# Asking for the W operands of the fourth and fifth expert group in front of the store of the last x rows

## The edit

Two calls of `load_slot`, for groups 3 and 4, are moved in front of the store of the last x rows, the first load of the second layer's weights and the load of the next x chunk; the loop over groups then asks for W operands from group 5 on. What each call waits for, moves and signals is unchanged.

```diff
             pairs(sp, pair)
+            for q in (3, 4):
+                load_slot(q)
             store_x(PAIRS - 1, 1)
             load_block(1, 0)
 
             for q in range(TOTAL):
                 layer, chunk, c, p = place(q)
-                if 3 <= q + 2 < TOTAL:
+                if 5 <= q + 2 < TOTAL:
                     load_slot(q + 2)
```

## What the kernel has to compute

```python
def _attn_ref(q, k, v, tau):                  # 4 batches, 8 heads, 576 rows, 64 columns
    scores = np.matmul(q, k.transpose(0, 1, 3, 2)) / np.sqrt(q.shape[-1])
    thresh = np.max(scores, axis=-1, keepdims=True) - tau
    scores = np.where(scores >= thresh, scores, -1000000000.0)
    scores = scores - np.max(scores, axis=-1, keepdims=True)
    attn = np.exp(scores)
    attn = attn / (np.sum(attn, axis=-1, keepdims=True) + 1e-09)
    return np.matmul(attn, v)

def _moe_ref(x, w_in, w_out):                 # x 2304x512, w_in 512x2048, w_out 2048x512
    h = x @ w_in
    return (h * np.clip(h + 3.0, 0.0, 6.0) / 6.0) @ w_out

def _moe2_ref(x, w_in, w_out):                # the same shapes, on the first block's result
    h = x @ w_in
    return (h - np.tanh(h)) @ w_out

def reference(**kwargs):
    ...
    x = np.ascontiguousarray(attn_out.transpose(0, 2, 1, 3)).reshape(B * S, H * D)
    x = _moe_ref(x=x, **moe_kwargs)
    return _moe2_ref(x=x, **moe2_kwargs)
```

## Baseline

| | |
|---|---|
| time, median of 3 runs (range) | 1114.37 us (1113.72 to 1114.46) |
| the profiled execution: its own time, its span | 1113.2 us, 1111.4 us |
| granted TensorE clock, mean of the span | 0.998 |
| TensorE matmul busy | 1092.8 us (98%) |
| VectorE, ScalarE, GpSimd busy | 619.0, 560.7, 447.0 us |
| chain that ended last, by engine | TensorE 98%, DMA 1%, SyncE's queue 1% |
| loads of W operands, 1024 KB each: median from issue to landing | 5.3 us |
| DMA, mean over the span | 213 GB/s |

### Profiler output for the unedited kernel

How to read it: one execution, slowest core, us unless ns; L and a number is a source line. 1 busy time by engine, 2 the same in 40 slices (tenths; PEclk the granted TensorE clock), 3 DMA queues, 4 the chain that set the end, 5 groups by cost and what they waited for, 6 DMA issues and landing times.

```text
span 1111.4 us, 21270 instructions
## 1 busy us (share of the span) xinstructions
PE 1092.8 (98%) x7584; PEld 1013.1 (91%) x7584; DVE 619.0 (56%) x1383; ACT 560.7 (50%) x1025; POOL 447.0 (40%) x390
## 2 busy tenths in 40 slices
PE   6999999999998999999999999999999999999998
PEld 5999999999998998889888998889888988898887
DVE  6899999999973433633633545643542543543311
ACT  6888888888872433433443453532432432333322
POOL 4666666666642245254353353322212212222122
PEclk9999999999999999999999999999999999999999
DMA  6554655555466697596597697774565465465261
GB/s 183 198 182 160 207 159 188 181 177 190 137 230 219 243 335 259 181 340 250 202 316 252 229 342 282 261 271 180 191 218 197 173 234 199 154 236 192 85 223 61
DMA packets 82000, 236.63 MB, mean 213 GB/s; under 512 B 7424, under 2 KB 11520, under 8 KB 79872
## 3 DMA queue, kind: packets, MB, share of 16 engines
q1 hardware_dynamic: 81920, 235.56, 60.3%
HBM read 187.83 MB, written 47.71 MB: 212 GB/s over the span
## 4 chain that ended last, share of the span: by engine, by line
PE 98%; DMA 1%; SPq 1%; DVE 0%; issue 0%; ACT 0%
PE h_ps L717 29%; PE y_ps L771 18%; PE y_ps L767 18%; PE turned L683 10%; PE scores L669 8%; PE turned L650 6%; PE h_ps L744 4%; PE turned L678 2%; PE turned L686 2%; PE turned L643 1%; DMA slot<-ws 1%; PE turned L654 1%; DMA consts<-tau_dram 0%; SPq L370 0%; SPq L366 0%; PE turned L652 0%
## 5 line engine op out<-in xcount | busy, mean ns | idle before, releaser
L618 POOL TENSOR_TENSOR g_lo<-g,g_hi 128x512 fp32r<-128x512 f32 (+1 forms) x160 | 187.1, 1191 | 515.3 <-ACT g_hi L981 515.3
L717 PEld LDWEIGHTS h_ps<-x_ops,slot 128*128 128x128 f32 x2688 | 338.9, 191 | 11.5
L717 PE MATMUL h_ps<-x_ops,slot 128*128 128x256 f32 x2688 | 342.1, 282 | 0.0
L1069 DVE SCALAR_TENSOR_TENSOR probs<-probs,thresh,expo 128x576 f32<-128x576 f32 x144 | 147.4, 1023 | 8.6 <-ACT expo L869 1.3
L869 ACT ACTIVATE expo<-probs,neg_max 128x576 f32<-128x576 f32 x144 | 111.9, 777 | 36.4 <-DVE probs L1069 28.5
L683 PE MATMUL turned<-v_nat,probsT 128*128 128x65 f32 x1024 | 128.7, 269 | 0.0
L683 PEld LDWEIGHTS turned<-v_nat,probsT 128*128 128x128 f32 x1024 | 124.4, 192 | 0.2
L767 PE MATMUL y_ps<-g_hi,wout_hi 128*128 128x512 f32 (+1 forms) x320 | 119.4, 373 | 0.0
L767 PE MATMUL y_ps<-g_hi,wout_lo 128*128 128x512 f32 (+1 forms) x320 | 119.4, 373 | 0.0
L767 PE MATMUL y_ps<-g_lo,wout_hi 128*128 128x512 f32 (+1 forms) x320 | 119.0, 372 | 0.0
L1130 DVE TENSOR_TENSOR u<-h_ps,c 128x256 f32<-128x256 f32 x64 | 27.2, 425 | 162.4 <-PE h_ps L717 156.4
(11 more groups left out here) (101 smaller groups left out, 1667.7 us busy)
## 6 DMA issues: line engine op xcount, KB each, us to landing
slot<-ws SPq DMA_DIRECT2D x80, 1024.0 KB, 5.3
slot<-ws SPq DMA_DIRECT2D x64, 768.0 KB, 7.0
ws<-slot SPq DMA_DIRECT2D x16, 1024.0 KB, 4.6
ws<-prep SPq DMA_DIRECT2D x16, 1024.0 KB, 9.8
v_nat<-v_dram SPq DMA_DIRECT2D x16, 520.0 KB, 3.6
w_block<-w_in_dram SPq DMA_DIRECT2D x32, 256.0 KB, 4.7
wout_raw<-w_out_dram SPq DMA_DIRECT2D x32, 256.0 KB, 4.5
q_raw<-qT_dram SPq DMA_DIRECT2D x32, 144.0 KB, 4.1
```

The lines of the kernel that those rows point to most:

```text
L618: pool.tensor_tensor(g_lo[:, q % 2, fi, 0:width], g[:, fi, 0:width], g_hi[:, q % 2, fi, 0:width].bitcast(F32), ALU.subtract).then_inc(g_lo ...
L717: last = pe.matmul(h_ps[:, bank, 0:HALF_T], slot[:, q % 3, wp, a, kb * P:(kb + 1) * P], x_ops[:, b, xp, kb * HALF_T:(kb + 1) * HALF_T], st ...
L1069: dve.scalar_tensor_tensor(p, p, thresh[:, side:side + 1], expo[:], ALU.is_le, ALU.mult).then_inc(masked, 1)
```

## Expected

TensorE, busy 98% of the span, was taken to bound the kernel; 3.67 us of stop plus 1.74 us of slow products gave 5.41, so 1114.37 - 5.41 = 1109.0 us, range 1107.6 to 1111.2.

## On the chip

Run time went down by 0.64%.

| | before | after |
|---|---|---|
| time, median (range, runs) | 1114.05 us (1113.45 to 1114.46, 4) | 1107.14 us (1107.06 to 1107.74, 4) |
| the profiled execution: its own time, its span | 1113.2 us, 1111.4 us | 1107.74 us, 1105.9 us |
| granted TensorE clock, mean of the span | 0.998 | 1.0 |

The ratio on record is 0.9936 (95% interval 0.9923 to 0.9948; the quotient of the two medians is 0.9938): 6.91 us less by the medians, clearly faster. It was forecast as 1109.0 us in 1107.6 to 1111.2; the time lies 0.5 us under the lower end.

A forecast was written before the change was run, and what follows sets the result against it.

The forecast's parts named there:

- this wait was the whole target: Expert stage, before group 3's h: TensorE's one stop there, 3.67 us late (349.75, not 346.08) because W operands had not landed.
- the load was late because SyncE stood at the store of the last x rows: Group 3's load, issued at 341.01 though its slot was free earlier; SyncE stood until 338.55, then issued store, weights, x first.
- the slow products come from the stop: Behind group 3's stop: clock 0.65, next 24 and 24 matmuls 1.74 us slower; without the stop that goes too.
- nothing else would hold TensorE up: Expert stage: store, weights and x chunk issued when they were; group 5's load has slack; everything later moves forward whole.
- 8.7 had been allowed: Group 5's load, issued at 341 and needed about 357: slack even at the 8.7 us that group 3's load took.
- The feared way to a slower time: First wide group: early loads delay x chunk, sums hold it up, about 1117 us; some 25 us slack; slower given 0.02.
- its two terms: At group 3's h and the products behind: 3.67 us of stop and 1.74 us of slow products, both to go.

## Looking back

### Why the direction was right and the size a little too small

**The main cause.** One stop of TensorE was removed, and the clock loss behind it. In front of the h of group 3 (the fourth, counted from 0) TensorE stood still for 3.55 to 4.05 us in the four executions of the kernel before that were traced, because the group's W operands, 1024 KB, were issued at 340.3 to 341.0 and landed 8.6 to 9.1 us later. With the load issued at 333.05 they land at 338.75, that h starts at 346.04 with no wait, and the granted clock, 0.65 (a mix of 1.2 and 2.4 GHz) over the 4.85 us behind the stop in the first trace, is 1.00. The time fell from 1114.05 to 1107.14 us.

**That this wait was the whole target: right.** No wait of TensorE is left in the expert stage. Of the two loads moved, the first did it: with that load alone in front of the store the kernel took 1107.8 us, 0.9938 of before, where the change as made gave 0.9936.

**That the load was late because SyncE stood at the store of the last x rows and then issued the store, the weights and the x loads first: the second half is shown, the first is not enough by itself.** With both loads behind the store, but in front of the two weight and two x transfers, the kernel took 1107.83 us (0.9939), and the load, issued at 338.80, was on its way for 6.4 us. In the kernel before it was issued at 341.01 and took 8.69 us. Putting the four transfers behind the load is enough; leaving the store behind it as well only widens a margin of 0.7 us to 7 us (landing at 338.75, need at 346.04). Whether the four transfers alone, without the stand at the store, would make the load late was not run.

**That the slow products come from the stop: right.** With 32 more products put into the wait, so that TensorE worked nearly through it, and the loads where they were, the clock stayed at 1.00, the next 24 products took 3.14 us, and the kernel took 1112.22 us, 0.17% less than before (interval 0.08 to 0.26%). By the medians the wait without the clock is worth about 1112.2 - 1107.8 = 4.4 us, and the clock about 1114.1 - 1112.2 = 1.9 us (1114.1 is the median of 32 executions of the kernel before on the same occasion). This split is an estimate: in the trace with the added products the load was on its way for 9.41 us, longer than in any of the four traces of before, so that the clock's share may be larger than 1.9 us; why it took longer there is not shown.

**That nothing else would hold TensorE up: right.** The store left at 338.50 (338.55 before). With the load for group 4 still on its way the store took 5.1 us to land and not 2.1, and the load for group 5 took 9.7 us where 8.7 had been allowed; it landed at 351.3, before its need at 357.5. The feared way to a slower time, x data so late that sums hold up the first wide group, was tried harder than the change does it: in the kernel with the loads behind the store the sums waited 2.63 us for x, and TensorE for nothing in the expert stage.

**The step that failed: the sum mixed two executions, and its two terms were too small for an ordinary one.** The forecast took 3.67 us of stop + 1.74 us of slow products = 5.41 us, both read in one profiled execution, from the median of the other executions, 1114.37. The profiled execution had taken 1113.2 us, under the lowest of the three runs (1113.72). Taken from its own time the sum gives 1113.2 - 5.41 = 1107.8 us; the trace after has 1107.74. The two terms are not constants of the kernel: in an execution of 1114.08 us they measured 4.05 and 2.67 us, 6.72 in all. Four traces of the kernel before, us, where excess is the time of the 24 products of the h and the 24 behind them, less the 2.88 + 2.83 us that they need at full clock:

| own time | stop | 24 + 24 products | excess | time less stop and excess | h of group 1 starts |
|---|---|---|---|---|---|
| 1110.84 | 3.55 | 3.13 + 2.83 | 0.25 | 1107.04 | 333.39 |
| 1112.76 | 3.70 | 4.63 + 2.80 | 1.72 | 1107.34 | 333.70 |
| 1113.20 | 3.67 | 4.34 + 3.11 | 1.74 | 1107.79 | 334.13 |
| 1114.08 | 4.05 | 5.49 + 2.89 | 2.67 | 1107.36 | 333.73 |

The start of group 1's h is read from the chain; in the 1113.2 us execution it is the line

```profile
334.13 2.88 PE h_ps L744 x24
```

The time less stop and excess spreads by 0.75 us, the own time by 3.24. What is left when stop and excess are taken away lies, in each of the four, within 0.05 us of the times of the changed kernel (1107.06 to 1107.74). Its spread is that of the start and the attention stage: the last column spreads by 0.74 us, and less that start the four are 773.63 to 773.66 us, where the trace after has 1107.74 - 334.08 = 773.66. So stop, excess and the moment at which the passage to the experts begins account for what these four executions differ by. Both terms of the forecast were right as mechanisms and small as sizes: by 0.4 us the stop, by 0.9 us the slow products, against the trace of the 1114.08 us execution. With 6.72 us in place of 5.41 the sum from 1114.37 gives 1107.65 us, still 0.5 us above the measured median; the start of group 1's h differs by more than that between executions.

**What stays open.** Why the same 1024 KB take 8.6 us in one execution and 9.1 in another, behind the same transfers, was not found. Nor was the 0.7 us between 1107.14 for the change and 1107.8 for its two variants (the first load alone moved, both loads behind the store) found; they ran on different occasions, by their ratios to the kernel before (0.9936, 0.9938, 0.9939) they cannot be told apart, and their traced executions took 1107.74, 1107.64 and 1107.59 us. Four traces do not show what sets the clock loss: in them the excess is roughly larger behind the longer stops, but too few stops were seen to tell its length from other causes.

### What to carry to other kernels

Where one engine issues all transfers in order, look in front of every wait of TensorE for transfers that stand ahead of the late one though nobody needs them for long; moving the late one past them cost TensorE nothing here, and four transfers in front of the load (2.3 us on its way, 2.2 us of issue) cost it about as much as the wait itself. A stop of TensorE of some 4 us should be priced with the slow products behind it, and as a range: here 0.25 to 2.67 us. Take terms that were read in a profile from the time of that same execution, and if it lies outside the other runs, widen the range by the difference.

### What the runs showed of the hardware that was not expected

The clock loss behind the stop at this one place is not a fixed price. Behind 3.55 us of standing still the granted clock stayed at 1.00; behind 3.67 and 3.70 us it was 0.65 and 0.68 over the 4.85 us from 349.75; with a stop of 4.05 us the clock was 0.50, which is 1.2 GHz, over the next 5.49 us, and the mean over the 4.72 us up to the end of that stop was already 0.86, so that it fell while TensorE stood still. In all four the clock was 1.00 over the stretch from 358 to 380 us.

The Trainium skill, in the page TensorE: Matmul & The Clock Gate, Part 1, section What's actually happening, says of the start of a kernel that the number of products at the low clock differs from run to run of one kernel. The traces here have a difference of that kind behind a stop in mid-kernel, with 24 products in 3.13, 4.34, 4.63 and 5.49 us, but the stops differ in length as well. The same section of the Trainium skill says that only two levels of the gate, half and full, were seen in three measured kernels. The stretch at 0.50 agrees, and 0.65 is then a stretch with some of each.

Executions of one kernel without any such stop lay within 0.7 us of one another (1107.06 to 1107.74, 1107.59 to 1108.0, 1107.56 to 1108.26, four of each); with the stop 32 of them spread over 3.6 us (1112.44 to 1116.07), and with the stop filled with products 11 of them over 2.15 us.
